# Second layer of the narrow experts on split operands, weight blocks loaded in other places

**Profile.** One profiled execution on the slowest core, in us unless ns is written; L12 is line 12 of the kernel. 1 busy time (PEld: TensorE's weight loads), 2 busy tenths in 40 slices (PEclk: granted clock), 3 DMA queues, 4 the chain that ended last, 5 costly groups with the idle time before them and its releaser, 6 DMA issues.

```text
span 399.9 us, 7249 instructions
## 1 busy us (share of the span) xinstructions
PE 392.4 (98%) x2666; PEld 365.3 (91%) x2668; DVE 242.7 (61%) x407; ACT 198.6 (50%) x392; POOL 90.5 (23%) x96
## 2 busy tenths in 40 slices
PE   8999999999999999999999999999999999999995
PEld 3689999999999799999999999999889998899984
DVE  5888988988988612211110111049999998877761
ACT  6969779769888312110110110146676756544531
POOL 1942322320600150772464300000000000000015
PEclk9999999999999999999999999999999999999999
DMA  7675934964400348999999999600000000000004
GB/s 286 236 183 144 229 78 137 286 145 123 167 2 2 107 162 322 415 348 339 330 376 366 391 343 369 232 2 1 2 0 2 1 0 2 0 2 0 0 5 157
DMA packets 15803, 62.89 MB, mean 157 GB/s; under 512 B 2960, under 2 KB 3856, under 8 KB 11552
## 3 DMA queue, kind: packets, MB, share of 16 engines
q1 hardware_dynamic: 14272, 58.61, 43.6%
q0 software_dynamic: 992, 3.19, 2.1%
q10 hardware_dynamic: 512, 0.73, 0.6%
HBM read 49.89 MB, written 3.19 MB: 133 GB/s over the span
## 4 chain that ended last, share of the span: by engine, by line
PE 92%; DVE 2%; DMA 2%; SPq 1%; ACT 1%; issue 0%; POOLq 0%; POOL 0%; DVEq 0%
PE ps L880 17%; PE ps L905 16%; PE ps L802 15%; PE ps L820 14%; PE ps L697 8%; PE ps L725 7%; PE ps L606 7%; PE ps L680 3%; DMA raw<-in_kt 2%; PE ps L563 2%; PE ps L779 1%; PE ps L856 1%; DVE ptl L1277 1%; PE ps L567 1%; PE ps L738 1%
## 5 line engine op out<-in xcount | busy, mean ns | idle before, releaser
L802 PE MATMUL ps<-xs,ring 128*128 x512 | 60.0, 277 | 0.3
L802 PEld LDWEIGHTS ps<-xs,ring 128*128 128x128 f32 x512 | 58.7, 192 | 1.1 <-issue 1.1
L820 PE MATMUL ps<-hs,ring 128*128 128x128 f32 (+1 forms) x512 | 59.2, 276 | 0.0
L820 PEld LDWEIGHTS ps<-hs,ring 128*128 128x128 f32 x512 | 58.5, 192 | 0.0
L1030 ACT ACTIVATE pth<-ps 128x384 fp32r<-128x384 f32 x96 | 41.9, 490 | 20.1 <-PE ps L725 19.4
L1277 DVE TENSOR_TENSOR ptl<-ps,pth 128x384 fp32r<-128x384 f32 x96 | 48.9, 551 | 4.2 <-ACT pth L1030 3.3
L1220 DVE TENSOR_REDUCE nmax<-ps 128x1 f32<-128x768 f32 x48 | 45.6, 954 | 4.8 <-PE ps L606 2.7
L606 PE MATMUL ps<-ops 128*128 128x384 f32 x192 | 44.1, 351 | 0.2 <-ACT ops L954 0.2
L987 ACT ACTIVATE prob<-ps,nmax 128x768 f32<-128x768 f32 x48 | 43.5, 906 | 0.1
L880 PE MATMUL ps<-yh,wih 128*128 128x384 f32 x128 | 43.0, 336 | 0.0
L880 PE MATMUL ps<-yh,winlo 128*128 128x384 f32 x128 | 42.8, 335 | 0.0
(11 more groups left out here) (169 smaller groups left out, 683.4 us busy)
## 6 DMA issues: line engine op xcount, KB each, us to landing
ring<-in_w SPq DMA_DIRECT2D x32, 1024.0 KB, 7.8
winraw<-in_w_in SPq DMA_DIRECT2D x8, 512.0 KB
woutraw<-in_w_out SPq DMA_DIRECT2D x8, 512.0 KB
ops<-kh SPq DMA_DIRECT2D x12, 192.0 KB, 6.9
ops<-qh SPq DMA_DIRECT2D x6, 384.0 KB, 9.2
xg<-rows SPq DMA_DIRECT2D x1, 1539.0 KB, 6.4
raw<-in_vt SPq DMA_DIRECT2D x4, 384.0 KB, 4.9
raw<-in_qt SPq DMA_DIRECT2D x3, 384.0 KB, 6.2
```

The lines of the kernel that those rows point to most:

```text
L802: last = mm(ps[:, fc // 2, (fc % 2) * WIDE:(fc % 2) * WIDE + W], wa[:, 2 * fc // KF, kd, P * (fc % (KF // 2)):P * (fc % (KF // 2)) + P], x ...
L820: last = mm(ps[:, 4 + half * KD // 2 + k, 0:W], wb[:, half, fc, P * k:P * k + P], hs[:, fc, 0:W], start=(fc == 0), stop=(fc == KF - 1))
```

**Timings so far.**

- time, median of 3 runs: 402.24 us (402.01 to 402.5)
- profiled execution: span 399.9 us
- TensorE matmuls: busy 392.4 us, 98% of the span; granted clock 1.00 in every stretch that was looked at
- VectorE, ScalarE, GpSimd: busy 242.7, 198.6, 90.5 us
- chain that ended last: TensorE 92%, VectorE 2%, DMA 2%
- of it, experts' layers L802 and L820: 15% and 14% of the span
- DMA, 200 to 215 / 215 to 230 / 230 to 245 us: busy share 1.01 / 0.99 / 0.94; 386 / 367 / 359 GB/s
- VectorE in the loop: 128x256 read of `ps` (L1354, L1348): mean 429 ns
- VectorE: 128x512 low part of a weight block (L1433): mean 684 ns
- GpSimd: the same (L529): mean 1269 ns

**Task.**

```python
x = attention(q, k, v, proj)                       # [768, 512]; only pairs in the same hash bucket
logits = x @ w_gate;  expert_idx = argmax(logits)  # 8 experts; gate_w = softmax weight of the chosen one
# the first `capacity` = 192 tokens of every expert are kept
h = maximum(einsum('ecd,edf->ecf', disp, w1), 0)   # w1: [8, 512, 1024]
y = einsum('ecf,efd->ecd', h, w2)                  # w2: [8, 1024, 512]
out[i] = gate_w[i] * y[expert_idx[i], pos[i]]      # 0 where the token was not kept
h = out @ w_in                                     # w_in: [512, 2048]
g = h * tanh(softplus(h))
return g @ w_out                                   # w_out: [2048, 512]
```

**Patch.** For an expert with at most 128 tokens, the ReLU output and the second weights are each split into a high and a low fp32r part (`hsh`, `hsl`, `w2hi`, and `w2lo0`, `w2lo1`), on ScalarE and VectorE. The second layer takes `hs` as the stationary operand and streams 512 columns of the weights, in three products for each of 8 blocks, 24 matmuls. Its output has the token on the partition; ScalarE copies it to `ysb`, and TensorE turns it with four transposes, `turn_rows`, behind the first block of the next expert (after the loop for the last). The 144 and 192 column windows keep float32 matmuls, in another order and other banks. The transposes of the gathered rows in expert 0 (`rows_in`) now stand in the program block of the narrow path. The raw weights of the last layers lie in one tile in another order: five of the 16 block pairs are loaded during attention, five in the loop (one in each of the last five turns of the SyncE loop, now unrolled), six after it. `w2` comes in halves of rows, not of columns. `HEAD` is 0, as the offset was before.

```diff
--- before.py
+++ after.py
@@ -85,6 +85,8 @@
     MIDDLE = 144
     WIDE = capacity
     NS = 10
+    BEFORE = 5
+    LAST_IN = 4
...
@@ -147,7 +149,7 @@
         ring = [place("ring0", [P, 4096], F32), place("ring1", [P, 4096], F32)]
         region = top[0]
         wa = ring[0][:, :].rearrange("p (h c n) -> p h c n", h=2, n=F // 2)
-        wb = ring[1][:, :].rearrange("p (h c n) -> p h c n", h=2, n=DM // 2)
...
         woh = place("woh", [P, NS, DM], F32R)
         weights_end = top[0]
         top[0] = late
-        winlo = place("winlo", [P, KFF, KD, P], F32R)
-        woutlo = place("woutlo", [P, KFF, DM], F32R)
+        wlow = place("wlow", [P, 2 * KFF, DM], F32R)
+        outs_at = late + LAST_IN * DM * 4
         top[0] = (weights_end - NT * (WIDE + DM + 1) * 4) // 64 * 64 - 64
-        assert top[0] >= late + KFF * DM * 4 + NS * DM * 4
+        assert top[0] >= late + 2 * KFF * DM * 4
         hot = place("hot", [P, NT, NARROW], F32)
         xg = place("xg", [P, NT, DM + 1], F32)
         assert top[0] <= weights_end
+        top[0] = late
+        w2lo1 = place("w2lo1", [P, KF // 2, DM], F32R)
+        assert top[0] == late + LAST_IN * DM * 4
+        top[0] = late + (LAST_IN + 2 * NS) * DM * 4
+        w2hi = place("w2hi", [P, KF, DM], F32R)
+        assert top[0] == late + 2 * KFF * DM * 4
+        top[0] = ring_at + 4096 * 4
+        w2lo0 = place("w2lo0", [P, KF // 2, DM], F32R)
+        assert top[0] <= region
+        top[0] = d_base
+        hsh = place("hsh", [P, KF, NARROW], F32R)
+        hsl = place("hsl", [P, KF, NARROW], F32R)
+        ysb = place("ysb", [P, DM], F32)
+        assert top[0] <= ring_at
         top[0] = d_base
         et = place("et", [P, 2, T], F32)
...
+        FIRST_TURN = E - 1 - (NS - BEFORE)
+        XT_BANKS = (SLOW, SLOW + 1, 0, 1, 2, 3)
+
+        def slot_in(f):
+
+            if f < NS:
+                return LAST_IN + f + (BEFORE if f >= BEFORE else 0)
+            return LAST_IN + 2 * NS + f - NS
+
+        def slot_out(f):
+
+            if f < NS:
+                return LAST_IN + f + (BEFORE if f < BEFORE else NS - BEFORE) + (0 if f < BEFORE else BEFORE)
+            return (LAST_IN + 2 * NS + KFF - NS + f - NS) % (2 * KFF)
+
+        def raw_in(f):
+
+            return wraw[:, slot_in(f), :].rearrange("p (k n) -> p k n", k=KD)
+
+        def low_in(f):
+
+            return wlow[:, slot_in(f), :].rearrange("p (k n) -> p k n", k=KD)
...
+            def first_blocks():
+
+                sp.dma_start(wraw[:, slot_in(0):slot_in(0) + BEFORE, :],
+                             w_in[:, 0:BEFORE, :, :].rearrange("p f k n -> p f (k n)")).then_inc(s["wi"], 16)
+                sp.dma_start(wraw[:, slot_out(0):slot_out(0) + BEFORE, :], w_out[:, 0:BEFORE, :]).then_inc(s["wo"], 16)
+
+            def block_weights(f):
+
+                here = s[f"wm{f if f < NS else f - f % 2}"]
+                sp.dma_start(raw_in(f), w_in[:, f, :, :]).then_inc(here, 16)
+                sp.dma_start(raw_out(f), w_out[:, f, :]).then_inc(here, 16)
 
...
+            first_blocks()
             sp.wait_ge(s["sc"], 16 * NT)
             sp.wait_ge(s["perm"], KD)
             sp.dma_start(xg[:, :, :], rows.rearrange("(p t) x -> p t x", t=NT)).then_inc(s["back"], 16)
...
-                hold(sp, s["passed_sp"], s["Yc"], i + 1)
-                second_weights(i + 1, 0)
-                hold(sp, s["passed_sp"], s["Yw"], i + 1)
-                second_weights(i + 1, 1)
-                hold(sp, s["passed_sp"], s["xt"], 6)
-                hold(sp, s["passed_sp"], s["wi"], 16 * i + 16)
-                hold(sp, s["passed_sp"], s["wo"], 16 * i + 16)
-                mish_weights(i + 1)
+                for half, (read, many) in enumerate((("Yc", i + 1), ("w2l", 4 * i + 4))):
+                    hold(sp, s["passed_sp"], s[read], many)
+                    second_weights(i + 1, half)
+                if i >= FIRST_TURN:
+                    hold(sp, s["passed_sp"], s["xt"], 6)
+                    block_weights(BEFORE + i - FIRST_TURN)
+            hold(sp, s["passed_sp"], s["Yw"], E)
+            for f in range(NS, KFF):
+                block_weights(f)
             sp.dma_start(toki[:, :], rows[:, DM:DM + 1].bitcast(U32).rearrange("(t p) x -> p (t x)", p=P),
                          allow_slow_non_contiguous=True).then_inc(s["tokr"], 16)
             sp.wait_ge(s["sp"], 16)
...
             add_logits(H - 3)
@@ -521,17 +596,16 @@
                                       in_=xg[:, t, :], in_offset=None).then_inc(s["sc"], 16)
 
             gp.wait_ge(s["xt"], 6)
+            gp.wait_ge(s["Yw"], 2)
             for f in range(NS):
...
@@ -792,8 +866,9 @@
             with pe.Fori(0, E) as e:
                 st, n_e = (pe.snap(x, min_val=0, max_val=T) for x in (at_r, many_r))
 
-                def window(W):
-                    for fc in range(KF):
+                def first_layer(W, fcs):
+
+                    for fc in fcs:
                         if fc % (KF // 2) == 0:
                             pe.wait_ge(s[f"wa{2 * fc // KF}"], 16 * (e + 1))
                         for kd in range(KD):
@@ -805,21 +880,75 @@
                                       start=(kd == 0), stop=(kd == KD - 1), skip_group_check=True)
                         if fc % 2:
...
+
+                def next_bounds():
+
+                    pe.reg_load([at_r, many_r], bounds[0:1, bass.ds(e + 1, 1), :].rearrange("p a b -> p (a b)"))
+
+                def rows_in():
+
+                    pe.wait_ge(s["back"], 16)
+                    for b in XT_BANKS:
+                        for i in range(4):
+                            kd, t = xt_block(b, i)
+                            last = mm(ps[:, b, P * i:P * i + P], xg[:, t, P * kd:P * kd + P], c32("ident"),
+                                      is_transpose=True, start=True, stop=True)
+                        last.then_inc(s["xt"], 1)
+
+                def turn_rows(count):
+
+                    for kd in range(KD):
+                        if kd % (KD // 2) == 0:
+                            pe.wait_ge(s["ye"], 2 * count - 1 + 2 * kd // KD)
+                        last = mm(ps[:, YT[2 * kd // KD], P * kd:P * kd + P], ysb[:, P * kd:P * kd + P], c32("ident"),
+                                  is_transpose=True, start=True, stop=True)
+                        if kd % (KD // 2) == KD // 2 - 1:
+                            last.then_inc(s["Ty"], 1)
+
+                def narrow():
+
+                    first_layer(NARROW, range(1))
+                    turn_rows(e + 1)
+                    first_layer(NARROW, range(1, KF))
+                    pe.wait_ge(s["ya"], 2 * e + 2)
+                    pe.wait_ge(s["yd"], 2 * e + 2)
+                    for fc in range(KF):
+                        if fc % 2 == 0:
+                            pe.wait_ge(s["Hd"], 2 + 4 * e + fc // 2 + 1)
+                            pe.wait_ge(s["w2l"], 4 * e + fc // 2 + 1)
+                        if fc == KF // 2:
+                            next_bounds()
+                        for n, (x, w) in enumerate(((hsh, w2hi[:, fc, :]), (hsh, low_second(fc)), (hsl, w2hi[:, fc, :]))):
+                            last = mm(ps[:, YB, :], x[:, fc, :], w, start=(fc == 0 and n == 0),
+                                      stop=(fc == KF - 1 and n == 2))
+                        if fc % (KF // 2) == KF // 2 - 1:
+                            last.then_inc(s[("Yc", "Yw")[2 * fc // KF]], 1)
+
+                def wider(W):
+
+                    first_layer(W, range(1))
+                    turn_rows(e + 1)
+                    first_layer(W, range(1, KF))
+                    pe.wait_ge(s["ya"], 2 * e + 2)
+                    pe.wait_ge(s["yd"], 2 * e + 2)
                     for half in range(2):
-                        pe.wait_ge(s["ya"], 2 * e + half + 1)
-                        pe.wait_ge(s["yd"], 2 * e + half + 1)
                         pe.wait_ge(s[f"wb{half}"], 16 * (e + 1))
...
                         if half:
-                            pe.reg_load([at_r, many_r], bounds[0:1, bass.ds(e + 1, 1), :].rearrange("p a b -> p (a b)"))
-                        for fc in range(KF):
-                            if half == 0 and fc % 4 == 0:
-                                pe.wait_ge(s["Ha"], 2 + 2 * e + fc // 4 + 1)
-                            elif half == 0 and fc % 4 == 2:
-                                pe.wait_ge(s["Hd"], 2 + 2 * e + fc // 4 + 1)
-                            for k in range(KD // 2):
-                                last = mm(ps[:, 4 + half * KD // 2 + k, 0:W], wb[:, half, fc, P * k:P * k + P],
-                                          hs[:, fc, 0:W], start=(fc == 0), stop=(fc == KF - 1))
+                            next_bounds()
+                        for k in range(KD):
+                            for fc in range(half * KF // 2, half * KF // 2 + KF // 2):
+                                if k == 0 and fc % 2 == 0:
```

(106 more changed lines are left out.)

138 lines of the change are left out of this document (67 added, 71 removed).

**Effect.** The edit saved 0.82% of the run time.

| | before | changed |
|---|---|---|
| median | 402.19 us (402.01 to 402.5, 4 runs) | 398.82 us (397.7 to 399.85, 4 runs) |
| ratio | | 0.9918, 95% interval 0.9896 to 0.994 |
| profiled execution, span | 399.9 us | 397.6 us |
| TensorE busy, instructions | 392.4 us, x2666 | 387.2 us, x2423 |
| VectorE / ScalarE busy | 242.7 / 198.6 us | 283.4 / 233.7 us |

The kernel is 3.4 us (0.8%) faster, in the medians. The two profiled executions lie 2.3 us apart, 2.9 us less in the loop and 0.6 us more in front of it. Timed runs of the changed program spread over 2.2 us here, those of the kernel before over 0.5 us. The profiled execution of the changed kernel took 399.76 us in the timing, near the slow end of its four runs (397.7 to 399.85 us), so the stalls that its profile shows need not be in each run.

What follows compares the result with a forecast made beforehand. TensorE was taken to set the end where the change acts; 10.1 us saved, less 3.2, 2.0 and 1.5 us added, nets 3.4 us, giving 398.9 us, with a range of 395.0 to 403.0 us.

Steps and rivals of the forecast that it cites:

- the sum: Whole kernel: 10.1 saved - 3.2 transposes - 2.0 idling - 1.5 before the last layers = 3.4 us less.
- Two of its terms, of 2.0 us and of nothing: Experts' loop: TensorE idling for ScalarE's copies, 2.0 us over five experts; new splits said to fit, with no cost entered.
- TensorE sets the end in the loop: Experts' loop: matmuls follow each other without a gap; transfers and the other engines run beside TensorE.
- Each second layer saves 1.65 to 1.7 us: Narrow experts: 24 split matmuls 0.23 us apart, about 5.5 us instead of 7.15; six experts give 10.1 us.
- Expert 0 keeps nothing, since its end waits for the gather: End of first expert: keeps nearly none of the saving; gather lands near 157.1 us, row transposes already began at 157.42.
- Four transposes cost 0.46 us in each of seven turns: Experts 1 to 7: four added TensorE transposes at 0.12 us each, 0.46 x 7 = 3.2 us.
- In five turns TensorE idles 0.4 us for ScalarE's two copies, 2.0 us in all: Transposes wait for two ScalarE copies, 0.388 us each, covered by four matmuls, 0.45 us; 0.4 us idle for five experts.
- Before the last layers 1.5 us: After the last expert: nothing covers copy, transpose and copy, adding 1.5 us.
- The splits fit in the turn, and cost nothing: VectorE in the loop: four subtractions and four reads make 7.2 us in a turn of some 13.6 us.
- The strongest way to slower: Second weights' second half over 1 us late in six experts, VectorE slowed by GpSimd: near 405 us; slower chance 0.15.
- The early weight blocks save nothing by themselves: Loop transfers: earlier blocks relieve nearly full DMA engines but save nothing, since no matmul there waited for them.

**Why the prediction was right, and where its terms were off.**

The change made the kernel 3.4 us faster, from 402.19 to 398.82 us (ratio 0.9918, 0.9896 to 0.994); 398.9 us was forecast. The main cause: in seven of eight experts the second layer streams 512 weight columns through 24 fp32r matmuls and takes 5.57 us of TensorE instead of 7.15 us. With only this undone, the turn of a narrow expert (from its first matmul to the first of the next expert) takes 14.73 us instead of 13.07 us, 1.66 us each.

That the sum hit is luck in two ways. Two of its terms, of 2.0 us and of nothing, were off by about 2 us each and in opposite ways. And the changed kernel's time varies by more than 2 us from run to run: in the two profiled executions the loop over the experts fell by 2.91 us, where the sum has 3.4, and the whole by 2.3 us; the median of four runs then lay within 0.1 us of the forecast.

- *TensorE sets the end in the loop.* Right. Before, the second layer's matmuls followed one another without a gap; an undisturbed narrow turn went from 14.29 to 13.07 us though VectorE and ScalarE got 40.7 and 35.1 us more work.
- *Each second layer saves 1.65 to 1.7 us.* Right. From the start of the layer to the start of the next one it saved 1.58 us (7.15 to 5.57); over the whole turn it is 1.66 us (14.73 against 13.07).
- *Expert 0 keeps nothing, since its end waits for the gather.* Right. TensorE stood 1.42 us for the gather and then 0.68 us for the next expert's w1. The second wait costs nothing by itself: with w1 issued ahead of the gather it was gone, and the first rows behind it took 0.65 us longer, probably for the copies to `xs`. Experts 0 and 1 together fell by only 0.50 us (32.47 to 31.97), where the sum had about 1.2 us; 0.6 us of what is missing are expert 1's, and are counted under the splits below.
- *Four transposes cost 0.46 us in each of seven turns.* They took 0.44 us; done twice, they added 0.40 and 0.44 us to undisturbed turns.
- *In five turns TensorE idles 0.4 us for ScalarE's two copies, 2.0 us in all.* Wrong, and this is the step that failed: nothing idles there. The cover was taken as 0.45 us, four matmuls of one row each; but a float32 matmul has two rows in the trace, and the cover of four lasts 0.89 to 0.99 us. The two copies take 0.66 us together, not 0.78. Between experts 3 and 4 the cover runs from 204.77 to 205.66 us and the copies from 204.97 to 205.63 us: they fit, by 0.03 us.
- *Before the last layers 1.5 us.* About right: the last expert's turn took 1.70 us more than an undisturbed one (14.77 against 13.07).
- *The splits fit in the turn, and cost nothing.* They fit when w2, the second weights, come on time, and this is where the 2.0 us went that the idling did not take. VectorE's low parts of w2 take 1.22 us alone, less than the 1.4 us assumed, but up to 1.97 us when GpSimd splits a weight block beside them. Experts 4 and 6 took 13.63 and 13.90 us instead of 13.07 us, 1.4 us in all; expert 1 took 13.69 us, 0.6 us more, of which 0.5 us are a wait for w2 that was 1.56 us late, without GpSimd beside.

The strongest way to slower was named as late second weights with VectorE slowed by GpSimd, at 6 us. Both happened, and cost about 2 us. ScalarE waited for w2 1.56 us in expert 1, 0.98 in expert 4 and 1.27 in expert 6, in three experts and not in six, and for the first half and not for the second; in experts 3 and 5 w2 came on time.

How late w2 may be depends on GpSimd. With GpSimd's splits held until each second layer's end, 0.93 us late cost nothing (a turn of 13.07 us), 1.19 us late cost 0.13 us and 1.39 us late 0.35 us. With GpSimd beside VectorE, 0.52 us late cost 0.12 us, 0.98 us late 0.56 us and 1.18 us late 0.77 us (a turn of 13.84 us). So TensorE loses what exceeds about 1.0 us of lateness without GpSimd and about 0.4 us with it. The lateness is what costs, since with w2 on time and GpSimd beside VectorE expert 3 took 13.07 us; GpSimd's work takes 0.6 us of the slack away. When w2 lands changes from run to run; that is likely one source of the changed program's spread (397.16 to 399.89 us in six runs, against 401.26 to 403.09 us in eleven runs of the kernel before beside them).

*The early weight blocks save nothing by themselves.* Right in the total: loading them where the first ones were loaded before gave 398.48 us against 398.82 and 398.62 us. In its profiled execution expert 0 took 19.03 us instead of 17.83 to 18.28 us, with longer waits for the gather and for w1, and experts 4 and 6 were shorter; one execution does not show that the early blocks are the reason.

No version clearly beats the changed kernel. With w1 ahead of the gather the kernel took 397.95 us, ratio 0.9906 (0.9891 to 0.9921), against 398.62 us, 0.991 (0.989 to 0.993), in the same rounds. Holding GpSimd and moving w1 took 2.1 us out of the loop in a profiled run, but the kernel took 397.99 us, ratio 0.9921 (0.9891 to 0.9951). Why the timed runs do not show the gain is open; part of it is likely which run was profiled. The profiled executions of the changed kernel took 399.76 and 399.89 us, the second the slowest of its six; those with GpSimd held, with w1 moved and with both took 397.31, 397.77 and 397.53 us, each the fastest of its own. The first matmul of the loop alone came anywhere from 142.83 to 143.84 us in the profiled runs.

**What to carry to other kernels.**

Count what covers a wait in time on the engine, not in matmuls of the program or rows of the trace: here the two differ by a factor of two for float32. When a faster engine shortens a turn, list what has to arrive once per turn and how late it may be; here the second weights could come about 1.0 us late at no cost, and about 0.4 us where another engine's work slowed their split. A wait that an edit removes may have covered another one: measure from a point in front of it to a point well behind it. And look at which run was profiled before comparing profiles: a slow execution of one version beside a fast one of another shows a gain that the medians do not.

**What the runs showed of the hardware.**

- VectorE's subtraction of two SBUF tiles and GpSimd's work on SBUF hold each other up for whole instructions: 1.22 to 1.97 us for 128x1024 on VectorE, 1.27 to 2.04 us for 128x512 on GpSimd, 0.61 to 1.61 us for GpSimd's copy.
- TensorE's granted clock fell from 1.00 to 0.50, from the 2.4 GHz to the 1.2 GHz level, after an idle stretch of 2.05 us ahead of the row transposes, and 24 transposes then took 4.49 instead of 2.84 us. After 1.42 us idle in the same place it stayed at 1.00, and so it did after 2.34 us in the version with the float32 second layer, where the first ten transposes took 1.30 us at a granted clock of 1.00. So the length of the idle stretch alone does not decide.
- TensorE can stand for 2.3 to 4.2 us in the middle of independent transposes with no wait that the profile shows, longer with DMA engines that are full (4.22 us) than with idle ones (2.30 us). The Trainium skill, "Runtime: NRT & Kernel Launch", section "Instruction fetch mechanics", says that an engine fetches its program through a DMA queue of its own, and that a taken branch out of the fetched pieces costs a fetch. That agrees with the part that grows with the DMA work; but with the code moved by 200 instructions the stop came at the same transpose, so the cause is not shown. A packet of the queue named "instruction" came 1.9 to 2.7 us before the end of each stop.
